# Masking the attention scores on VectorE instead of TensorE in half of the doubles, with the down stage dealt anew

## The diff under test

From double 9 on TensorE leaves the mask out and starts the bank with the scores; VectorE adds the mask to the scores in PSUM before it takes the maximum. Where both blocks of a double use the same stretch of the mask this is one addition over 128 x 1024, else (doubles 9 and 13) two over half of it each. In the second and third cycle the 32 down pieces are dealt 11, 7, 7, 7 to the four steps, where it was 13, 6, 5, 8.

```diff
+        masked_done = sem("masked_done")
...
+        MATMUL_MASKS = CYCLES[1][0] + 2
...
-        SHARES = [[6, 8, 9, 9], [13, 6, 5, 8], [13, 6, 5, 8], [13, 11, 8]]
+        SHARES = [[6, 8, 9, 9], [11, 7, 7, 7], [11, 7, 7, 7], [13, 11, 8]]
...
-                for c in range(2):
+                for c in range(2 if n < MATMUL_MASKS else 0):
...
-                                          k_sb[rows, max(0, j - 1):max(0, j - 1) + 2, 2 * c + i, :], start=False, stop=True,
+                                          k_sb[rows, max(0, j - 1):max(0, j - 1) + 2, 2 * c + i, :],
+                                          start=n >= MATMUL_MASKS, stop=True,
...
             def softmax_maximum(n):
 
                 dve.wait_ge(score_done, n + 1)
+                if n >= MATMUL_MASKS:
+                    starts = [0 if (2 * n + u) % NB else WINDOW for u in range(2)]
+                    parts = [(slice(0, 4), starts[0])]
+                    if starts[0] != starts[1]:
+                        parts = [(slice(2 * u, 2 * u + 2), starts[u]) for u in range(2)]
+                    for tiles, at in parts:
+                        s = score.rearrange("p h (i n) -> p h i n", i=4)[:, :, tiles, :]
+                        m = mask[:, at:at + P].unsqueeze(1).unsqueeze(1).to_broadcast(
+                            [P, 2, tiles.stop - tiles.start, P])
+                        last = vec.tensor_tensor(s, s, m, ALU.add)
+                    last.then_inc(masked_done, 1)
+
+                    dve.wait_ge(masked_done, n - MATMUL_MASKS + 1)
                 vec.tensor_reduce(out=negmax[:, n % RING, :].rearrange("p (h i) -> p h i", h=2),
```

## The computation

```python
# attention: q, k, v are (4, 8, 576, 64), window 64
scores = scale * q @ k.T
scores = np.where((rel >= 0) & (rel < 64), scores, -1e9)
scores = scores - scores.max(-1)
attn = np.exp(scores); attn = attn / (attn.sum(-1) + 1e-9)
x = attn @ v                                   # to (4, 576, 512)
# first block, 512 -> 1024 -> 512
h = relu(x @ w_in)
x2 = (h * sigmoid(conv3(h)) ) @ w_out
# second block
h = relu(x2 @ w_in2); u, v = halves(h)
out = (u * (w_spatial @ layernorm(v) + b_spatial)) @ w_out2
```

## The kernel as it stood

| | |
|---|---|
| median of 3 runs | 502.85 us (501.11 to 503.06) |
| span of the profiled execution (its own time is given as this span only) | 503.9 us |
| TensorE matmul busy | 480.2 us, 95% |
| VectorE busy | 270.6 us, 54% |
| ScalarE busy | 250.8 us, 50% |
| GpSimd busy | 87.4 us, 17% |
| chain that ended last: TensorE, ScalarE, VectorE | 83%, 6%, 5% |
| largest lines of that chain | dense L430 44%, pt_ps L430 9%, score L430 8% |

### Its profile

The page is one execution under the profiler, slowest core; times in us unless marked ns, Lnnn a source line. Parts: engine busy times, 40 slices in busy tenths (PEclk is TensorE's granted clock), DMA queues, the critical chain, the costliest instruction groups (busy, mean ns, idle before and its releaser), DMA issues.

```text
span 503.9 us, 9327 instructions
## 1 busy us (share of the span) xinstructions
PE 480.2 (95%) x3776; PEld 434.6 (86%) x3776; DVE 270.6 (54%) x481; ACT 250.8 (50%) x657; POOL 87.4 (17%) x152
## 2 busy tenths in 40 slices
PE   4699599999999999999999999999999999999997
PEld 3589489888888888888899989989998999989997
DVE  2569975598548956497349644834054503550030
ACT  3679854686439835586058474335213621261212
POOL 2482133041312232142012110000000100010000
PEclk9689989999999999999999999999999999999999
DMA  8941144002330312001500600001000010002002
GB/s 326 392 123 61 43 132 184 1 1 65 126 105 1 105 43 85 1 0 46 186 2 1 202 0 1 0 1 63 32 2 2 27 68 1 0 1 95 1 0 96
DMA packets 13439, 33.03 MB, mean 66 GB/s; under 512 B 1362, under 2 KB 1362, under 8 KB 13396
## 3 DMA queue, kind: packets, MB, share of 16 engines
q1 hardware_dynamic: 13396, 32.43, 18.6%
HBM read 27.71 MB, written 4.72 MB: 64 GB/s over the span
## 4 chain that ended last, share of the span: by engine, by line
PE 83%; ACT 6%; DVE 5%; DMA 2%; issue 1%; POOL 1%; SPq 1%; POOLq 0%; ACTq 0%; DVEq 0%
PE dense L430 44%; PE pt_ps L430 9%; PE score L430 8%; PE pt_ps L641 6%; PE score L641 6%; PE dense L501 4%; PE pt_ps L479 4%; PE score L465 2%; DMA qk<-qk_steps 2%; ACT vp L693 1%; DVE wr L928 1%; POOL ident L1275 1%; PE score L452 1%; DVE negmax L894 1%; DVE qk L1080 1%
## 5 line engine op out<-in xcount | busy, mean ns | idle before, releaser
L430 PE MATMUL dense<-xr,wr 128*128 128x512 f32 (+2 forms) x480 | 101.2, 371 | 0.7 <-DVE xr L913 0.7
L430 PE MATMUL dense<-ar,wr 128*128 128x512 f32 (+2 forms) x456 | 99.6, 374 | 1.3 <-DVE wr L928 1.3
L430 PEld LDWEIGHTS dense<-xr,wr 128*128 128x128 f32 x480 | 87.8, 188 | 13.3 <-DVE xr L913 0.9
L430 PEld LDWEIGHTS dense<-ar,wr 128*128 128x128 f32 x456 | 82.3, 188 | 12.8 <-DVE wr L928 1.9
L951 DVE SCALAR_TENSOR_TENSOR tmp<-tmp,taps 128x512 f32<-128x512 f32 (+2 forms) x80 | 57.0, 713 | 23.8 <-ACT tmp L743 22.3
L1202 POOL TENSOR_TENSOR vp<-vp,recip 128x1024 f32<-128x1024 f32 x17 | 32.6, 1917 | 102.4 <-DVE recip L907 102.4
L693 ACT ACTIVATE vp<-score,bias 128x128 f32<-128x128 f32 x128 | 45.0, 382 | 10.4 <-DVE bias L898 9.1
L430 PE MATMUL dense<-wr,xr 128*128 128x512 f32 x216 | 49.7, 390 | 0.0
L430 PEld LDWEIGHTS dense<-wr,xr 128*128 128x128 f32 x216 | 40.4, 188 | 8.2
L735 ACT ACTIVATE tmp<-dense 128x512 f32<-128x512 f32 (+2 forms) x40 | 22.0, 549 | 33.1 <-PE dense L430 33.1
L1275 POOL TENSOR_TENSOR ident<-ident,minus_half 128x1 f32<-128x1 f32 x18 | 9.9, 548 | 151.6 <-DVE ident L1070 151.6
(11 more groups left out here) (105 smaller groups left out, 705.3 us busy)
## 6 DMA issues: line engine op xcount, KB each, us to landing
vp<-v_rows SPq DMA_DIRECT2D x32, 256.0 KB, 3.7
qk<-qk_steps SPq DMA_DIRECT2D x10, 768.0 KB, 4.5
out_t<-vp SPq DMA_DIRECT2D x16, 288.0 KB, 2.1
x2keep<-w_in SPq DMA_DIRECT2D x2, 1024.0 KB, 9.1
qk<-w_in SPq DMA_DIRECT2D x1, 2048.0 KB, 8.0
qk<-qk_steps SPq DMA_DIRECT2D x3, 512.0 KB, 5.0
x2keep<-w_out SPq DMA_DIRECT2D x1, 1280.0 KB, 13.3
vp<-w_spatial_t SPq DMA_DIRECT2D x1, 1152.0 KB
```

The source lines that it names most:

```text
L430: last = mm(dst, stationary(a, t), moving(c, t), start=(t == 0 and n == 0), stop=(t == of - 1 and n == 2))
```

## On the chip

The kernel now needs 0.9% more time.

| | before | after |
|---|---|---|
| median of the runs | 502.68 us (501.11 to 503.06) | 508.69 us (507.10 to 508.88) |
| span of the profiled execution | 503.9 us | 507.0 us |
| TensorE matmul busy | 480.2 us | 479.5 us |
| VectorE busy | 270.6 us | 281.4 us |

The ratio of after to before is 1.009, 95% interval 1.005 to 1.0129: slower, by less than 2%. (The ratio is an estimate from the runs; the quotient of the two medians is 1.012.) Measured again with both kernels on one chip, 12 runs against 34, it is 1.0054 (1.0025 to 1.0082). The runs of either kernel scatter by about 6 us there, with the granted clock of the whole run (before: 500.74 us at 0.997, 507.21 us at 0.979); at the same clock of 0.990 the means are 503.7 us before (16 runs) and 506.5 after (4 runs). The two profiled executions both have 0.983, and differ by 3.1 us.

What follows compares the result with a forecast made beforehand. TensorE's chain was taken to bound 95 to 240 us. Each of two cycles pays 2.4 us in waits and regains 1.4, +1.0; less 0.35 for the last double, about +1.7 us: 504.3 us, range 501.3 to 506.6.

Steps and rivals of the forecast that it cites:

- Its sign: Whole kernel: about +1.7 us; chance slower 0.21, within 0.5% 0.65, faster by over 0.5% 0.14.
- waits that the added pass brings: Second and third cycles, first three steps: one more VectorE pass makes TensorE wait, 2.4 us a cycle.
- 9 times about 0.345 us, 3.1 us: TensorE, doubles 9 to 17: removing the mask matmuls takes about 0.345 us each off its chain, 3.1 us.
- the score bank, freed by the exponentials, at the end of the first step: Third cycle: exponentials end at 178.7, TensorE is ready at 178.0 and waits 0.8 us for the bank.
- GpSimd's product behind it: Third cycle, first step: product ends at 181.3, transposes want it at 180.7, 0.6 us more.
- the exponentials at the end of the second step: Third cycle: they end near 187.5, TensorE is ready at 187.1; part of 0.9 us in all.
- the product behind them: Third cycle, second step: GpSimd's product ends at 190.0, wanted at 189.5; part of 0.9 us in all.
- VectorE's copy of the first down bank in the third step: Third cycle, third step: piece 25 on TensorE needs this copy, a wait of about 0.1 us.
- VectorE held by the slow subtraction: Third cycle, second step: subtraction, moved to 181.8, delays the addition though scores are there at 179.6; 0.9 us in all.

## Review

### Why the prediction was wrong

The forecast was +1.7 us on 502.85, most likely within 0.5%. Measured beside each other the change costs 0.54% (0.25 to 0.82%), and the two profiled spans differ by 3.1 us. The forecast was a difference of two terms, a gain of TensorE time and waits that the added pass brings. Its sign was right, its waits were right in sum, and its gain was nearly twice too large. (The time it named, 504.3 us, is not quite its own sum: 502.85 and 1.7 are 504.55.)

In what follows a double is the unit of attention work, two blocks of 64 queries for all heads. A step handles one double (scores, values, transposes) together with a share of the down stage's 32 pieces, and a changed cycle has four steps. "The stretch" runs, in one trace, from the first scores of the second cycle to those of double 17: both changed cycles and eight of the nine masks, all at a granted clock of 1.00. It takes 114.76 us in the kernel before and 117.93 us after.

**The main cause of the outcome.** The addition of the mask, 1.22 us a double, lengthens the loop scores, maximum, exponentials, next scores, and TensorE, which waited nowhere in this stretch before, waits for that loop in the first three steps of each of the two cycles. The step lengths without waits are those of a kernel with the new deal of the pieces (11, 7, 7, 7 for 13, 6, 5, 8) and all masks on TensorE, less 0.19 us a step for the masks. Against them the steps of the second cycle are longer by 0.83, 0.56, 0.89 and 0.03 us, 2.3 us a cycle. The masks taken off TensorE give 0.19 us each. Two cycles of 2.3 less nine times 0.19 is +2.9 us, against 3.1 in the two profiled spans. With the addition made twice, the same three steps grew by a further 1.35, 1.26 and 1.28 us.

**The step that failed: "9 times about 0.345 us, 3.1 us" taken off TensorE.** The duration was read off the chain of waits, which gives each line the time from the end of the piece before to its own. For a group that leads the switch from one matmul shape to another, that is not what its removal saves. With the masks of doubles 9 to 17 left out and added nowhere, the stretch over eight of them shrank from 114.76 to 113.23 us, 0.19 us each; with them written twice it grew to 116.39, 0.20 each. From the first matmul of the group to the values behind it the time went from 1.21 to 1.04 us. The term was 1.7 us, not 3.1. With it the same sum gives 4.8 - 1.7 = +3.1 us, which is what the profiled spans show.

**The waits: right in sum, by errors that offset each other.** The forecast was worked out for the third cycle, at five places, here with what the trace lists at each. For the score bank, freed by the exponentials, at the end of the first step: 0.8 us forecast, 0.68 listed. For GpSimd's product behind it: 0.6 and 0.33. For the exponentials at the end of the second step: 0.4 and 0.28. For the product behind them: 0.5 and 0.23. For VectorE's copy of the first down bank in the third step: 0.1 and 0.32. That is 2.4 us forecast and 1.8 listed, but the steps of that cycle grew by 2.4 (0.74, 0.73, 0.88 and 0.03). The missing half microsecond is lost at the same waits: the list counts a wait from the end of the matmul before, and in an unbroken run the next matmul begins before that end (one of 128x512 lasts 0.39 us and the next begins about 0.23 us after it). So the product was overrated, the copy underrated, and that the sum came out is in part luck.

**VectorE held by the slow subtraction: right.** It was said that VectorE's last gated subtraction, 2.42 us beside GpSimd's product, would keep VectorE from the second step's addition. It did: in the second cycle the addition began at 124.31 us, 1.6 us after the scores were ready. With that subtraction moved behind the second maximum, the second step's waits went, but only 0.57 us was won in the two cycles: the wait for the copy grew from 0.24 to 0.60 us, since the copy stood behind the reciprocals, at a fixed distance from the scores. With the copy moved in front of them too, the stretch came down to 115.49 us.

**What the forecast never weighed: the two parts of the change against each other.** It took the new deal of the down pieces as given. The deal alone cost nothing (ratio 0.9997, interval 0.9972 to 1.0023) and the masks alone 1.4 us in the stretch, but together they cost 3.2. The first step's chain starts late, since VectorE gets to the addition about 3 us after the scores are there, still busy with the up stage, so that step needs its 13 pieces to cover the longer chain; the deal 11, 7, 7, 7 takes two away just there. It also puts the piece that waits for the copy into the third step.

**The bounds.** With the gain at 1.7 us the forecast would have been 506.0 us, inside its range, which ended at 506.6. The measured 508.69 lies 2.7 us above even that. The range stood around a median of three runs, 502.85 us, while the kernel before runs from 500.7 to 507.2 us on one chip, with its granted clock between 0.997 and 0.979. Of the 6.0 us between the two first medians the spans at equal clock show 3.1; the rest did not come back when both kernels ran beside each other (507.12 against 504.10). This scatter arises early: in twelve traces of these kernels the granted clock of the first 50 us lies between 0.83 and 1.00 and that of the next 32 us between 0.89 and 0.95, and the second cycle begins between 105.75 and 111.11 us; from 82 us to the end of the stretch the clock is 1.00 in all of them. What sets the clock early in the run was not looked into.

**Could the change have paid?** With both moves on VectorE, the subtraction behind the second maximum and the copy in front of the third step's reciprocals, and the deal 13, 6, 6, 7, no wait is left, and the kernel takes 0.9972 (0.9945 to 1.0000) of the time before, the stretch 1.4 us less. With the masks put back on TensorE and the rest kept, the stretch was 114.76 us, that of the kernel before, so all the gain is the masks'.

### What to carry to other kernels

Before moving work off a saturated engine, measure what leaving it out gives: the chain of waits listed a short matmul group with 0.345 us where its removal gave 0.19. Then lay the destination's whole loop beside the work that covers it, step by step, and deal that work again for the longer loop: here the same masks moved to VectorE cost 3.2 us, cost 1.4 us or gave 1.4 us in the stretch, by the deal and by where two VectorE operations stood. When a wait is taken away, look at once for the next fixed chain behind it, since half of the first repair came back as a wait for the copy.

### What the hardware showed unexpectedly

A 64x64 matmul group behind the 128x128 ones starts its weight load after 0.35 us of issue time, in which nothing that the trace shows is waited for, whether it leads with the mask or with the scores, so removing the leader doesn't remove that; the score group itself took 1.04 us when it led and 0.97 us behind the mask. The Trainium skill, page "TensorEngine Tiling (Array Packing)", section "Key Properties", says that changing the tiling mode drains TensorE; the 0.35 us in front of either leader agrees with it, though no run here separates a drain from other issue time.

VectorE's subtraction with both inputs in SBUF took 2.42 us beside GpSimd's product of 1.90 us and 0.69 us once it ran without it. The product ran from 121.94 to 123.84 us and the subtraction from 121.97 to 124.39, so it ended 0.55 us after the product, as if it had stood still until then. The addition of the mask, with the scores in PSUM, took its usual 1.23 us beside that product (131.22 to 132.45, the product 130.52 to 132.42). The Trainium skill, page "GPSIMD Engine Reference", section "Specifications", names contention between GpSimd and VectorE instructions with two SBUF inputs; both measurements agree.
